# The fourth residual product of each batch moves to another pair of PSUM banks, and its residual add is split into halves

**Profiler page.** How to read it: one execution, slowest core, us unless ns; L and a number is a source line. 1 busy time by engine, 2 the same in 40 slices (tenths; PEclk the granted TensorE clock), 3 DMA queues, 4 the chain that set the end, 5 groups by cost and what they waited for, 6 DMA issues and landing times.

```text
span 953.9 us, 14670 instructions
## 1 busy us (share of the span) xinstructions
PE 925.2 (97%) x5980; PEld 864.1 (91%) x5980; DVE 606.5 (64%) x935; ACT 375.5 (39%) x564; POOL 345.3 (36%) x222
## 2 busy tenths in 40 slices
PE   6699999999999999999999998999999999999998
PEld 5589899999998998999989997999999989999987
DVE  6794665656746656566346698876567676656660
ACT  3562443434424434344224344533434343434331
POOL 4742644446436344454304223322122322232220
PEclk8899999999999999999999999999999999999999
DMA  9806116035062151240312202020202020200001
GB/s 315 270 20 199 56 41 192 34 88 179 12 169 86 30 190 47 69 148 12 128 56 94 99 24 72 12 72 23 83 23 73 23 72 23 74 32 13 33 23 55
DMA packets 50482, 77.84 MB, mean 82 GB/s; under 512 B 4336, under 2 KB 22768, under 8 KB 49520
## 3 DMA queue, kind: packets, MB, share of 16 engines
q1 hardware_dynamic: 45808, 67.48, 22.3%
q10 hardware_dynamic: 4608, 9.44, 2.6%
HBM read 56.97 MB, written 18.89 MB: 80 GB/s over the span
## 4 chain that ended last, share of the span: by engine, by line
PE 87%; DVE 8%; DMA 2%; issue 2%; ACT 1%; POOL 0%; ACTq 0%; SPq 0%; DVEq 0%
PE psum L434 50%; PE psum L426 27%; PE psum L492 4%; PE psum L573 2%; PE psum L468 2%; DVE psum L1230 1%; PE psum L527 1%; DMA plain_arena<-in_q 1%; DVE plain_arena L1233 1%; DVE plain_arena L1275 1%; DVE split_arena L1257 1%; DVE plain_arena L1273 1%; DVE split_arena L1393 0%; PE psum L447 0%; DMA plain_arena<-in_k 0%
## 5 line engine op out<-in xcount | busy, mean ns | idle before, releaser
L434 PE MATMUL psum<-split_arena 128*128 128x288 f32 x4032 | 560.3, 297 | 10.3 <-DVE plain_arena L1233 5.0
L434 PEld LDWEIGHTS psum<-split_arena 128*128 128x128 f32 x4032 | 545.7, 189 | 18.2 <-DVE plain_arena L1233 6.9
L426 PE MATMUL psum<-split_arena 128*128 128x512 f32 x1248 | 299.0, 394 | 4.7 <-DVE split_arena L1393 2.7
L426 PEld LDWEIGHTS psum<-split_arena 128*128 128x128 f32 x1248 | 232.3, 189 | 52.0 <-DVE split_arena L1393 3.6
L1519 POOL TENSOR_TENSOR plain_arena<-plain_arena 128x576 f32<-128x576 f32 x64 | 107.7, 1683 | 281.3 <-ACT plain_arena L886 281.3
L1278 DVE SCALAR_TENSOR_TENSOR plain_arena<-plain_arena 128x576 f32<-128x576 f32 x64 | 96.2, 1503 | 2.2
L1273 DVE TENSOR_SCALAR plain_arena<-plain_arena 128x576 f32<-128x576 f32 x64 | 36.0, 563 | 90.1 <-ACT plain_arena L880 90.1
L1476 POOL TENSOR_TENSOR plain_arena<-plain_arena 128x576 f32<-128x576 f32 x32 | 46.5, 1454 | 121.4 <-DVE plain_arena L1213 121.4
L880 ACT ACTIVATE plain_arena<-psum 128x576 f32<-128x576 f32 x64 | 41.6, 650 | 105.7 <-PE psum L434 73.8
L886 ACT ACTIVATE plain_arena<-plain_arena 128x576 f32<-128x576 f32 x64 | 43.7, 683 | 42.9 <-DVE split_arena L1393 39.8
L1213 DVE SCALAR_TENSOR_TENSOR plain_arena<-psum,plain_arena 128x576 f32<-128x576 f32 x32 | 26.2, 818 | 53.4 <-PE psum L573 53.4
(11 more groups left out here) (79 smaller groups left out, 775.3 us busy)
## 6 DMA issues: line engine op xcount, KB each, us to landing
x_dram<-plain_arena ACTq DMA_DIRECT2D x32, 288.0 KB, 2.1
plain_arena<-x_dram SPq DMA_DIRECT2D x8, 1152.0 KB, 5.7
out_rows<-plain_arena SPq DMA_DIRECT2D x36, 256.0 KB, 2.0
plain_arena<-in_v SPq DMA_DIRECT2D x32, 256.0 KB, 3.3
plain_arena<-in_kT SPq DMA_DIRECT2D x7, 1152.0 KB, 9.3
plain_arena<-in_k SPq DMA_DIRECT2D x7, 1024.0 KB, 5.7
plain_arena<-in_q SPq DMA_DIRECT2D x7, 1024.0 KB, 5.7
plain_arena<-in_w_in SPq DMA_DIRECT2D x8, 512.0 KB, 5.6
```

The source lines that it names most:

```text
L426: mm = e.matmul(out, stat[s], mov[m], start=first and n == 0, stop=last and n == 2, skip_group_check=True)
L434: mm = e.matmul(out[:, h, 0:NH], stat[s], mov[m][:, h * NH:(h + 1) * NH], start=first and n == 0, stop=last and n == 2, skip_group_check=True)
```

**Timings so far.**

- time, median of 3 runs: 957.06 us
- the profiled execution: time, span: 955.77 us, 953.9 us
- granted TensorE clock, mean: 0.991
- busy: TensorE, VectorE, ScalarE, GpSimd: 97%, 64%, 39%, 36%
- the chain that ended last: TensorE, VectorE: 87%, 8%
- VectorE's line 1230 waiting for a store of x1: 1.7 us, once

**Reference program.**

```python
# attention with feature maps, per head (batch 8, 8 heads, 576 tokens, 64 channels)
q_s = softmax(q, axis=-1);  k_s = softmax(k, axis=tokens)
x = (q_s @ (k_s^T @ v))  ->  (8, 576, 512)
# gated layer
h = gelu(x @ w_in);  u, v = halves of h
v_n = (v - mean(v)) / sqrt(var(v) + 1e-6) * g_ln
gated = u * (w_sg @ v_n + b_sg)
x1 = x + gated @ w_out                     # the "residual product" plus x
# convolved layer
h = relu(x1 @ w_in2)
out = (h * sigmoid(conv3(h))) @ w_out2
```

**Modification.** Residual product 3 goes to set A, where product 0 was, and so waits for the add of product 0 instead of that of product 1. In every batch but the first, value unit 0 takes set B and value unit 1 set A. The add of product 3 is done in two halves of 288 columns, with a semaphore of its own for the first; value unit 1 starts its first bank behind the first half and its second bank behind the second. Both of the first two gate units wait for both value activations. VectorE does the add of product 2 ahead of the low half of `x_piece` 0, not behind it, and the wait for the store buffer of x1 stands between the two operations of an add, not ahead of both.

```diff
--- before.py
+++ after.py
@@ -150,7 +150,7 @@
         x_tail = split_arena[:, G_AT:G_AT + DT * P].rearrange("p (d n) -> p d n", d=DT)
 
         kv_sums = psum[:, 4:6, :].rearrange("p a (b n) -> p a b n", b=2)
-        o_sets = [set_a, set_b, psum[:, 4:6, :], set_b]
+        o_sets = [set_a, set_b, psum[:, 4:6, :], set_a]
         o_sets_last = o_sets[:3] + [psum[:, 6:8, :]]
 
         psum_row = psum[:, :, :].rearrange("p a n -> p (a n)")
@@ -199,7 +199,7 @@
         u_done, u_gelu = sem("u_done"), sem("u_gelu")
         sg_done, sg_affine, gate_done, g_hi, g_lo = (
             sem(n) for n in ("sg_done", "sg_affine", "gate_done", "g_hi", "g_lo"))
-        o_done, o_half, o_add = sem("o_done"), sem("o_half"), sem("o_add")
+        o_done, o_half, o_last, o_add = sem("o_done"), sem("o_half"), sem("o_last"), sem("o_add")
         x1_out = [sem("x1_out_even"), sem("x1_out_odd")]
 
         x2_in, x2_hi, x2_lo = sem("x2_in"), sem("x2_hi"), sem("x2_lo")
@@ -255,6 +255,9 @@
         def negs(b):
 
             return 2 * b + DT
+
+        def v_set(b, u):
+            return main_sets[u if b == 0 else 1 - u]
 
         def v_slot(j):
 
@@ -509,9 +512,9 @@
                     e.wait_ge(x_lo, 2)
                 if ds[0] == 0 and not (isinstance(b, int) and b == 0):
                     if u == 0:
-                        e.wait_ge(o_add, b * DT - 3)
+                        e.wait_ge(o_add, b * DT - 2)
                     elif u == 1:
-                        e.wait_ge(o_add, b * DT)
+                        e.wait_ge(o_last, b)
                     else:
                         e.wait_ge(o_add, b * DT - 1)
                 for d in ds:
@@ -529,7 +532,9 @@
                                           skip_group_check=True)
                         continue
                     for n, j in enumerate(UNITS[u]):
-                        out = main_sets[u][:, n, :]
+                        out = v_set(b, u)[:, n, :]
+                        if ds[0] == 0 and d == 0 and u == 1 and n == 1 and not (isinstance(b, int) and b == 0):
+                            e.wait_ge(o_add, b * DT)
                         at = d * T + j * P
                         stat = [split_arena[:, X_AT + h * DT * T + at:X_AT + h * DT * T + at + P] for h in (0, 1)]
                         mm = three(out, stat, [win[h][:, d, F:2 * F] for h in (0, 1)], d == 0, d == DT - 1)
@@ -539,7 +544,7 @@
             def u_unit(b, f):
 
                 if f < 2:
-                    e.wait_ge(v_gelu, b * NU + f + 1)
+                    e.wait_ge(v_gelu, b * NU + 2)
                 else:
                     e.wait_ge(u_gelu, b * FT + f - 1)
                 for d in range(DT):
@@ -591,7 +596,7 @@
                     elif isinstance(b, int) and b == B - 1:
                         e.wait_ge(x_lo, B * DT)
                     else:
-                        e.wait_ge(o_add, b * DT + 2)
+                        e.wait_ge(o_add, b * DT + 1)
                 for f in fs:
                     if d == 0:
                         e.wait_ge(g_lo, b * FT + f + 1)
@@ -814,7 +819,7 @@
                     e.wait_ge(w_sg_lo[1], 1)
                 if u == 2:
                     e.wait_ge(v_tail_sum, b + 1)
-                src = vg[0:rows, t:t + n, :] if u == 2 else main_sets[u]
+                src = vg[0:rows, t:t + n, :] if u == 2 else v_set(b, u)
                 e.activation(vg[0:rows, t:t + n, :], src, ACT.Gelu_apprx_tanh).then_inc(v_gelu, 1)
 
             def copy_tail(b):
@@ -1222,14 +1227,25 @@
             def add_x(b, d):
 
                 e.wait_ge(o_done, b * DT + d + 1)
+                bank = o_set(b, d)[:, :, 0:NH]
+                if d == DT - 1:
+                    for h in HALVES:
+                        cols = slice(h * NH, (h + 1) * NH)
+                        e.tensor_tensor(bank[:, h, :], bank[:, h, :], f32(xT[0][:, d, cols]),
+                                        ALU.add).then_inc(o_half, 1)
+                        e.wait_ge(o_half, b * (DT + 1) + DT + h)
+                        if h == 0:
+                            e.wait_ge(x1_out[d % 2], b * 32 + 16)
+                        e.tensor_tensor(x1[:, d % 2, cols], bank[:, h, :], f32(xT[1][:, d, cols]),
+                                        ALU.add).then_inc(o_last if h == 0 else o_add, 1)
+                    return
+                e.tensor_tensor(bank, bank, f32(xT[0][:, d, :]).rearrange("p (a b) -> p a b", a=2),
+                                ALU.add).then_inc(o_half, 1)
                 if d >= 2:
                     e.wait_ge(x1_out[d % 2], b * 32 + 16)
                 elif not (isinstance(b, int) and b == 0):
                     e.wait_ge(x1_out[d % 2], b * 32)
-                bank = o_set(b, d)[:, :, 0:NH]
-                e.tensor_tensor(bank, bank, f32(xT[0][:, d, :]).rearrange("p (a b) -> p a b", a=2),
-                                ALU.add).then_inc(o_half, 1)
-                e.wait_ge(o_half, b * DT + d + 1)
+                e.wait_ge(o_half, b * (DT + 1) + d + 1)
                 e.tensor_tensor(x1[:, d % 2, :].rearrange("p (a b) -> p a b", a=2), bank,
                                 f32(xT[1][:, d, :]).rearrange("p (a b) -> p a b", a=2), ALU.add).then_inc(o_add, 1)
 
@@ -1370,9 +1386,9 @@
                     lo_w2(5)
                 add_x(m, 0)
                 add_x(m, 1)
+                add_x(m, 2)
                 if a is not None:
                     lo_x(a, 0)
-                add_x(m, 2)
                 if a is None:
                     set_edges()
                     convolve(0, 0)
```

**Predicted.** The prediction took TensorE to bound the kernel, busy for 97% of the span. Its terms, minus 5.0, plus 0.3, plus 0.9 and minus 0.4, sum to minus 4.2 us, so 952.9 us, between 951.7 and 955.2.

**Effect.** The edit saved 0.57% of the run time.

The changed kernel takes 952.09 us (median of six runs, 951.18 to 954.74); the kernel before, run beside it, takes 957.70 us (957.01 to 959.41). The ratio is 0.9943, with a 95% interval of 0.9927 to 0.9959: faster by 0.4 to 0.7%. The profiled execution took 951.53 us, its span is 949.7 us, 4.2 us less than before. The medians differ by 5.6 us and the profiled executions by 4.2 us, since the profiled execution of the kernel before, 955.77 us, is one of its quickest (19 later runs of it took 955.3 to 960.1 us). What follows compares stretches of traces, one trace for each kernel.

The account below looks back on a forecast made before the run.

Parts of the forecast that it names:

- The first mis-sized term: Seven batch boundaries, ahead of residual product 3: TensorE's stop of 0.72 us for the add of product 1 goes, minus 5.0 us.
- The second: Batch boundaries: the low half of `x_piece` 0 just fits ahead of `x_piece` 1; where it does not, plus 0.3 us in all.
- The third: First batch: the first gate unit waits for both value activations and starts 0.9 us later, plus 0.9 us.
- The fourth term: Last batch, VectorE on the chain: a first add runs during the store's wait, a little lost to the split add, minus 0.4 us.
- the rival mechanism in the forecast: Every boundary: the store lands 0.7 us late, the low half too, and `x_piece` 1 stops TensorE; about 957.6 us.

**Why the prediction was right.**

The forecast was 952.9 us, in a range of 951.7 to 955.2, and 952.09 us was measured; by the traces, minus 4.2 us was forecast and minus 4.2 us measured. The main cause is as forecast. All four terms of the sum were mis-sized, and that their errors cancelled is luck; the medians of the two kernels differ by 5.6 us, not by 4.2.

The main cause of the gain: at each of the seven boundaries TensorE stopped ahead of the fourth residual product until VectorE had finished the add of the second, whose banks it took. In the first product's banks it goes on without a stop, and the boundaries became 6.03 us shorter in sum. With the old banks put back and all else of the change kept, the seven stops returned (5.9 us of waiting), the boundaries were 0.86 us longer than in the kernel before, and the kernel took 959.5 us, 0.2% more than the kernel before. With the new banks alone 3.6 of the 6.0 us were won.

The first mis-sized term: the stop was priced at its idle time, 0.72 us, 5.0 in all. It is worth 0.98 us, the difference between 7.16 and 6.18 us from product 0's add to the next value matmul at the first boundary, and so about 6.8 in all. Idle time in TensorE's row is counted from the end of the last matmul, but a running stream does not wait for that end: these matmuls last 0.29 to 0.30 us and start every 0.13 us. Across the stop 1.01 us lie between two starts instead of 0.13, and from the first matmul behind it to the next 0.24 instead of 0.13; that is 0.88 and 0.11 us. The gap in the weight loads (0.95 us) was the better price. The page "TensorE: Matmul & The Clock Gate" of the Trainium skill says in "Single matmul latency" that a single bf16 matmul of N columns, at the full clock, lasts (398 + N)/2.4 ns, an estimate of 286 ns at 288 columns. The trace, of fp32r matmuls and with ends that the profile models, has 292 to 296 ns for most, and agrees within 4%.

The second: I allowed 0.3 us in all for boundaries where VectorE, with the third add moved ahead, hands over the low half of the x piece too late. It cost about 0.8. At the first boundary the low half is in time: the x piece starts 0.18 us behind its end, at the usual distance from the matmul before. At the other six it starts 0.05 us behind its end, and there it has waited: the wait put between the two operations of an add makes VectorE later by 0.07 us in each of two adds. At five of them TensorE's start is delayed by 0.02 us only, but the matmul behind it again comes after 0.24 us instead of 0.13, so that even this short wait costs some 0.12 us, and the gain falls from 0.97 to about 0.86 us. At the sixth the store of x1 landed late, the add paused for 0.23 us, and the gain was 0.73:

```profile
357.43 0.76 DVE L1249 TENSOR_TENSOR plain_arena<-psum,split_arena 128x576 f32<-128x576 f32 x1 [0.23 <-DMA x_dram<-plain_arena]
```

That was the rival mechanism in the forecast, a store landing late; it struck, once, and cost about 0.13 us more there instead of 0.7 at each boundary.

The third: the first batch was priced at 0.9 us, the time from the end of the wait for one value activation to that for both. The stop did grow by 0.91 us, from 1.76 to 2.67. But TensorE's granted clock, 1.00 there before, then was 0.51 for the two microseconds from 58 to 60 (about 1.2 GHz instead of 2.4), and 1.07 us more were lost, 1.98 in all. With the wait for one activation put back in the first batch alone the stop was 1.77 us, the clock 1.00, and the loss 0.03 us. In the other three kernels that were measured, which wait for both, the stop was 2.67, 4.24 and 4.27 us and the clock fell in each. That holds for this place; elsewhere in the runs the length of a stop did not decide by itself. The same page of the Trainium skill says in "What's actually happening" that a gate passes a share of the clock pulses according to how busy TensorE has been of late; the fall behind the longer stop agrees with that. In the forecast the stop was a delay only, and its effect on the clock was not in the sum.

The fourth term, minus 0.4 us at the last batch from VectorE's earlier adds, was not there: nothing was won behind 532 us. The adds did end earlier on VectorE, the last by 4.76 us where all else was 4.2 us earlier. But ScalarE's next ReLU also needs a product of TensorE, the second hidden unit of the convolved layer. In the kernel before that product was there at 552.75 us and ScalarE, which first issues the store behind VectorE's last add, was free at 552.79, so either would have held the ReLU; now the product comes last. The chain that ended last shows it (start, us, what). Just ahead of the ReLU it has ScalarE's store in the kernel before, and TensorE's matmuls in the changed kernel:

```profile
552.46 0.33 ACTq L849
```

```profile
538.77 9.87 PE psum L437 x72
...
548.74 0.66 ACT plain_arena L885
```

The forecast for the terms was -5.0, +0.3, +0.9 and -0.4; measured are -6.8 and +0.8 (together -6.0), +2.0 and 0, and another -0.1 ahead of the first of them. The 5.6 us between the medians are more than the traces' 4.2 us. The kernel before scatters by itself, from 955.3 to 960.1 us in 19 runs; between the traces of the six kernels there is scatter up to 52 us (from -1.83 to +0.44 us) and near 578 us, at stops early in the convolved layer (0 to 1.5 us). Which of it makes up the difference of the medians was not isolated.

**What to carry to other kernels.**

Give a product the banks that come free first, and then look at who reads them next: the swap was worth 3.6 us alone and 6.0 us once VectorE's order let the last add end in time; doing the last add in two halves added nothing that the traces show. A stop of TensorE was worth more than its idle time (0.98 us for 0.72, 0.46 us for 0.17); read it from the distance between two fixed instructions, or, more roughly, from the gap in the weight loads. A wait that is loosened for simplicity ("both activations") in a place where TensorE already stands idle can cost, as here, the granted clock on top of the wait; keep the narrow condition for the special first pass.

**What the runs showed of the hardware.**

Ahead of the first gate unit the clock fell behind stops of 2.67 us (to 0.51 in the changed kernel) and 4.24 us (0.51 from 56 to 60, with the old banks), and not behind 1.76 and 1.77 us. Length alone does not decide. In the kernel with the new banks and the new order but a whole last add, TensorE stopped for 3.30 us at 42.89 us, and the clock stayed at 1.00:

```profile
42.89 1.06 PE L437 MATMUL psum<-split_arena 128*128 128x288 f32 x6 [3.30 <-DVE split_arena L1158]
```

```profile
40.00:47.00 7.00, 3.81 (x18) 2.97 (x18) 6.17 (x9) 3.64 (x5) 6.06 (x4) 1.00 0.79 270
```

Behind the stop of 1.97 us near 578 us it stayed at 1.00 in the changed kernel, and was 0.64 over the four microseconds around it in the kernel with the first-batch wait put back. Here two windows of the kernel with the new banks alone, with the same 1.97 us stop ahead of 579.61:

```profile
576.00:580.00 4.00, 2.03 (x8) 1.34 (x9) 3.93 (x5) 3.91 (x7) 1.49 (x1) 0.99 0.00 0
580.00:584.00 4.00, 4.00 (x17) 3.51 (x16) 4.00 (x5) 1.59 (x3) 1.76 (x1) 0.59 0.00 0
```

Each such fall cost 1.3 to 1.5 us near 578 us. What tips it stays open.

At the boundaries, the first matmul behind a wait, one of 0.02 us included, is followed by the next only after 0.24 us instead of 0.13 us (288 columns; 0.34 instead of 0.23 at 512), so a wait that shows in no row still cost about 0.12 us.

A VectorE add of 128 x 576 takes 0.76 us and one of 128 x 288 0.46 us, so halving an operation costs 0.16 us more in sum. An additional, already satisfied wait between two dependent VectorE operations moved the second by 0.07 us (0.87 against 0.80 us from start to start); in one and the same trace the adds with such a wait have the longer distance and those without it the shorter.
